# An expert layer behind a recurrence: one load moved behind a gather, one subtraction moved, idle matmuls added, one product taken apart

**Profiler page.** How to read it: one execution, slowest core, us unless ns; L and a number is a source line. 1 busy time by engine, 2 the same in 40 slices (tenths; PEclk the granted TensorE clock), 3 DMA queues, 4 the chain that set the end, 5 groups by cost and what they waited for, 6 DMA issues and landing times.

```text
span 1194.4 us, 36541 instructions
## 1 busy us (share of the span) xinstructions
PE 1070.4 (90%) x14208; PEld 977.7 (82%) x14208; DVE 838.2 (70%) x1742; ACT 516.9 (43%) x961; POOL 479.6 (40%) x478
## 2 busy tenths in 40 slices
PE   2799999999999722899999999999899999999996
PEld 1577877777777711899899899899899899899996
DVE  6899999999899775775774774774774774774221
ACT  6677777777777331323323323323323323323321
POOL 6677666776666433602402402402402402502500
PEclk8999999999999855999999999999999999999998
DMA  6333434333333343011021021021021021030000
GB/s 126 63 74 86 86 86 86 86 82 82 67 86 86 75 158 126 27 64 63 7 84 54 12 88 46 13 95 36 13 93 39 13 101 30 13 110 21 21 1 20
DMA packets 171793, 75.19 MB, mean 63 GB/s; under 512 B 148208, under 2 KB 166384, under 8 KB 171760
## 3 DMA queue, kind: packets, MB, share of 16 engines
q1 hardware_dynamic: 168688, 65.30, 21.1%
q0 software_dynamic: 3072, 9.44, 2.4%
HBM read 65.29 MB, written 9.44 MB: 63 GB/s over the span
## 4 chain that ended last, share of the span: by engine, by line
PE 53%; DVE 8%; issue 2%; POOL 0%; DMA 0%; ACT 0%; DVEq 0%; POOLq 0%; ACTq 0%
PE tb L1883 26%; PE acc L1546 6%; PE acc L1548 6%; PE acc L1547 6%; PE tb L1546 2%; PE tb L1547 2%; PE tb L1548 2%; DVE levels L1328 1%; PE ps_r L1464 1%; DVE hid_low L1737 1%; DVE thr L1272 1%; DVE slot L1280 1%; DVE lows L1330 1%; DVE level_rows L1325 0%; PE tb L1529 0%
## 5 line engine op out<-in xcount | busy, mean ns | idle before, releaser
L1721 ACT CAST ab_high<-ab 128x384 fp32r<-128x384 f32 x96 | 49.3, 513 | 226.8 <-DVE ab L1804 208.3
L1804 DVE TENSOR_TENSOR ab<-tb,a_sb 128x384 f32<-128x384 f32 x96 | 53.4, 556 | 100.1 <-PE tb L1883 94.7
L1594 POOL TENSOR_TENSOR w_low<-w1s,w_high 128x384 fp32r<-128x384 f32 x62 | 62.3, 1014 | 151.2 <-ACT w_high L1669 151.2
L1519 POOL DMA_INDIRECT xg<-x_rows,tok_next x24 | 23.9, 995 | 241.7 <-issue 208.0
L1883 PE MATMUL tb<-x_high,wb_high 128*128 128x384 f32 x288 | 99.6, 346 | 0.0
L1883 PE MATMUL tb<-x_high,wa_high 128*128 128x384 f32 x288 | 97.6, 339 | 0.0
L1546 PE MATMUL acc<-wo_high,ab_high 128*128 128x384 f32 x288 | 96.9, 336 | 0.4 <-DVE ab_low L1807 0.4
L1883 PE MATMUL tb<-x_high,wa_low 128*128 128x384 f32 x288 | 97.1, 337 | 0.0
L1548 PE MATMUL acc<-wo_high,ab_low 128*128 128x384 f32 x288 | 96.5, 335 | 0.0
L1547 PE MATMUL acc<-wo_low,ab_high 128*128 128x384 f32 x288 | 96.5, 335 | 0.0
L1883 PE MATMUL tb<-x_high,wb_low 128*128 128x384 f32 x288 | 96.4, 335 | 0.0
(11 more groups left out here) (296 smaller groups left out, 3079.9 us busy)
## 6 DMA issues: line engine op xcount, KB each, us to landing
w1s<-in_moe_w SPq DMA_DIRECT2D x8, 1536.0 KB, 6.4
w2s<-in_moe_w SPq DMA_DIRECT2D x8, 1536.0 KB, 10.1
a_re_in<-in_a_re SPq DMA_DIRECT2D x32, 192.0 KB, 3.1
a_im_in<-in_a_im SPq DMA_DIRECT2D x32, 192.0 KB, 3.6
qk<-in_q SPq DMA_DIRECT2D x26, 192.0 KB, 2.7
qk<-in_k SPq DMA_DIRECT2D x26, 192.0 KB, 3.2
vv<-in_v SPq DMA_DIRECT2D x48, 96.0 KB, 2.8
x_rows<-ysb SPq DMA_DIRECT2D x24, 192.0 KB, 2.6
```

Source lines behind the costliest of these rows:

```text
L1594: nc.gpsimd.tensor_tensor(w1p[1][:, f % NW1, :, :], w1_tile(f), w1p[0][:, f % NW1, :, :].bitcast(F32), ALU.subtract).then_inc(s["w1_low"], 1)
L1721: nc.scalar.copy(abp[0][:, f % 2, :], ab[:, f % 2, :]).then_inc(s["ab_high"], 1)
L1804: nc.vector.tensor_tensor(ab[:, f % 2, :], tb[(2 * f + 1) % 4][:, 0:CAP], a_sb[:, f % 2, :], ALU.mult).then_inc(s["ab_made"], 1)
```

**Timings so far.**

| what | before |
|---|---|
| median of 3 runs | 1199.14 us |
| profiled execution: its own time / its span | 1196.34 us / 1194.4 us |
| PE busy | 1070.4 us (90% of the span) |
| DVE / ACT / POOL busy | 838.2 / 516.9 / 479.6 us |
| routing of the first expert, alone | from 421 us to 459 us |
| loads of the first expert's weights issued (w1s, w2s) | at 453.60 and 454.09 us |
| first matmul of the first expert | at 474.44 us |
| PE waiting in the second layer for the low part of the hidden tile | 16.9 us in 21 waits |
| of these, from 580 to 690 us | 4.2 us in 6 waits, the longest 1.8 |

**Computes.**

```python
# 1. a gated recurrence over time, complex state 48x48 per head: x is 3072 rows of 384
# 2. experts: every expert gets exactly 384 of the 3072 tokens
logits = x @ w_gate                        # (3072, 8)
order = np.argsort(-logits.flatten())      # best (token, expert) pairs first
for idx in order:
    tok, e = idx // E, idx % E
    if assigned[tok] >= 0 or counts[e] >= cap: continue
    assigned[tok] = e; counts[e] += 1
for e in range(8):
    mask = assigned == e
    h = np.maximum(x[mask] @ w1[e], 0.0)   # 384x384 @ 384x1024
    out[mask] = h @ w2[e]                  # 384x1024 @ 1024x384
# 3. the same rows through a shared gated layer
return (out @ w_a) * (out @ w_b) @ w_out   # 384 -> 1536 -> 384
```

**Change tried.** Five edits. The load of the first expert's second weights (`w2s`) waits until GpSimd has issued the three token gathers. In every expert the low part of the last hidden tile (`hidden_low(p, 7)`) is put ahead of the piece that takes the fourth answer, instead of behind it. Sixteen matmuls on the resident `wo` go in between the first routing and the first transposes; they write a bank that nothing reads before it is overwritten. The tiles of the first layer use the four banks in another turn, and tile 0 waits part by part for the high and then the low part of x, where it waited for all of the low part. In the first routing one matmul pair starts on an earlier signal. GpSimd also waits for two low parts of w1 before it goes on with them.

```diff
@@ route_vector, alone
-            v.tensor_reduce(sure_p[:], sure[:], AX.X, ALU.add)
+            ins = v.tensor_reduce(sure_p[:], sure[:], AX.X, ALU.add)
+            if alone:
+                ins.then_inc(half_asked, 1)
@@ route_tensor
-        asked()
+        first_half()
         nc.tensor.matmul(ps_r[:, 0:E * G], tri[:], between[:]..., start=True, stop=False)
         if alone:
             nc.tensor.matmul(ps_r[:, 0:E * G]..., ones[:], to_each_g(sure_p[:]), start=False, stop=False)
+            asked()
@@ load_expert
         sp.wait_ge(s["w2_low"], after("w2_low", r, FT1, back=1))
+        if first:
+            sp.wait_ge(tokens_sent, 1)
         sp.dma_start(w2s[:], rows_of(w2)).then_inc(m_sem["w2_gathered"], 16)
@@ gpsimd
             gather_tokens(pool, 0)
+            pool.sem_inc(tokens_sent, 1)
             for i in range(EARLY_LOWS, EARLY_LOWS + MID_LOWS):
                 piece_low(i, homes[i])
+            pool.wait_ge(s["w1_low"], after("w1_low", 0, 2))
+            pool.sem_inc(pool_pass, 1)
             split_weights(0, 2)
@@ scalar and vector: the bank of tile f
-   tb[f % 4][:, 0:CAP]
+   tb[(f + 2) % 4][:, 0:CAP]
@@ vector, expert
                 hidden_low(p, 6)
                 next(pieces, None)
+                hidden_low(p, 7)
                 next(pieces, None)
-                hidden_low(p, 7)
                 for k in range(KT):
                     dve.wait_ge(s["x2_high"], after("x2_high", p, k + 1))
@@ tensor
+            for _ in range(WARM_UP):      # WARM_UP = 16
+                nc.tensor.matmul(tb[3][:, 0:HD], wo[0][:, 0, 0:P], wo[0][:, 0, :], start=True, stop=True)
             turn_x(pe, 0)
@@ tensor, hidden
-                    for k in range(KT):
-                        mm = three(tb[f % 4][:, 0:CAP], [w[:, f % NW1, k, :] for w in w1p], [x[:, k, :] for x in x2],
-                                   k == 0, k == KT - 1)
+                    bank = tb[(f + 2) % 4][:, 0:CAP]
+                    high, low = (w[:, f % NW1, :, :] for w in w1p)
+                    if f == 0:
+                        for k in range(KT):
+                            pe.wait_ge(s["x_high"], after("x_high", p, k + 1))
+                            nc.tensor.matmul(bank, high[:, k, :], x2[0][:, k, :], start=(k == 0), stop=False)
+                            nc.tensor.matmul(bank, low[:, k, :], x2[0][:, k, :], start=False, stop=False)
+                        for k in range(KT):
+                            pe.wait_ge(s["x_low"], after("x_low", p, k + 1))
+                            mm = nc.tensor.matmul(bank, high[:, k, :], x2[1][:, k, :], start=False, stop=(k == KT - 1))
+                    else:
+                        for k in range(KT):
+                            mm = three(bank, [high[:, k, :], low[:, k, :]], [x[:, k, :] for x in x2],
+                                       k == 0, k == KT - 1)
@@ tensor, expert
-                pe.wait_ge(s["x_low"], after("x_low", p, KT))
                 layers = [(hidden, 0)]
```

More of the change, by code:

```diff
@@ L50 @@
 FOUND_AT = 64
+WARM_UP = 16
 HALVES = (slice(0, G // 2), slice(G // 2, G))
@@ L1219, in experts @@
     sp_pass = sem("sp_pass")
+    tokens_sent = sem("tokens_sent")
     w_loaded = [sem(f"w_loaded{i}") for i in range(NRAW)]
@@ L1498, in experts, with load_expert @@
     off = lambda ap: bass.IndirectOffsetOnAxis(ap=ap, axis=0)
-    def load_expert(sp, r):
+    def load_expert(sp, r, first=False):
         sp.wait_ge(s["expert_found"], after("expert_found", r, 1))
@@ L1576, in _ @@
             sp.wait_ge(w_high, NPIECE)
-            load_expert(sp, 0)
+            load_expert(sp, 0, first=True)
             for n in range(2):
@@ L1702, in expert @@
                     act.wait_ge(s["h_summed"], after("h_summed", p, f + 1))
-                    nc.scalar.activation(hid[0][:, f % 2, :], tb[f % 4][:, 0:CAP], ACT.Relu).then_inc(s["h_high"], 1)
+                    nc.scalar.activation(hid[0][:, f % 2, :], tb[(f + 2) % 4][:, 0:CAP], ACT.Relu).then_inc(s["h_high"], 1)
                     if f + NW1 < FT1:
@@ L1736, in hidden_low @@
                 dve.wait_ge(s["h_high"], after("h_high", p, f + 1))
-                nc.vector.scalar_tensor_tensor(hid[1][:, f % 2, :], tb[f % 4][:, 0:CAP], 0.0,
+                nc.vector.scalar_tensor_tensor(hid[1][:, f % 2, :], tb[(f + 2) % 4][:, 0:CAP], 0.0,
                                                hid[0][:, f % 2, :].bitcast(F32), ALU.max, ALU.subtract
```

**After the run.** The changed kernel takes 1183.73 us (median of 4 runs, 1181.68 to 1188.91), against 1198.26 us for the kernel before in the same comparison. By the medians that is 14.5 us faster. The forecast was 1180.5 us, 18.6 us faster.

What follows compares the result with a forecast made beforehand. Two places were taken to bind: the wait for the token gather before the first expert, and TensorE's wait before each last second-layer tile. 6 + 9.6 + 3 = 18.6 us off 1199.1 gives 1180.5 us, between 1175 and 1187.

Steps and rivals of the forecast that it cites:

- The six experts in between: Last second-layer tile of each later expert but the last: 1.76 us wait removed, 1.6 us kept, times six, 9.6 us.
- The first expert: Wait of 2.85 us before its last second-layer tile and the 0.55 clock behind it: 3 us expected.
- The start: Token numbers to first second-layer tile: gather 4.3 us sooner, entry up to 3 us, less late second weights; 6 us.
- The wait for the second weights: First second-layer tile: second weights land at about 471.5 us, so it waits for their parts to about 473.6.
- The idle matmuls: Sixteen matmuls before the first expert, entered at clock 0.50: with the entry by parts, up to 3 us back.
- The strongest way to a slower kernel: Gather keeps its 6.4 us, second weights stall 3 us, late low parts cost 0.6 us net per expert: 1206 us; slower 0.02.

**Why the prediction was right in direction and range, and too large by 4 us.**

**The main cause.** Most of the time came from one moved line. In each expert that carries routing, TensorE stood 1.8 to 2.9 us before the last tile of the second layer, because the low part of its input (a 0.56 us subtraction on VectorE) lay behind a chain of 2.6 us that narrows the thresholds. The second expert before, with the chain from 592.43 to 594.99 us and the subtraction behind it, then the same expert after:

```profile
592.43 0.17 DVE L1315 SCALAR_TENSOR_TENSOR lacking<-ps_r,need 64x8 f32<-64x8 f32 x1 [1.57 <-PE ps_r L1464]
...
594.68 0.31 DVE L1272 TENSOR_SCALAR thr<-iota,steps,lows 128x64 f32<-128x64 f32 x1
595.12 0.56 DVE L1737 SCALAR_TENSOR_TENSOR hid_low<-tb,hid_high 128x384 fp32r<-128x384 f32 x1
```

```profile
586.64 0.56 DVE L1747 SCALAR_TENSOR_TENSOR hid_low<-tb,hid_high 128x384 fp32r<-128x384 f32 x1 [1.87 <-ACT hid_high L1713]
587.23 0.17 DVE L1317 SCALAR_TENSOR_TENSOR lacking<-ps_r,need 64x8 f32<-64x8 f32 x1
...
589.48 0.32 DVE L1274 TENSOR_SCALAR thr<-iota,steps,lows 128x64 f32<-128x64 f32 x1
```

With the subtraction ahead of the chain, all seven waits are gone. With this move alone in the kernel before, the kernel took 1187.39 us against 1199.19, ratio 0.9898, where the whole change gave 0.9884; in its trace the seven experts were 8.2 us shorter, against 10.4 us with the whole change.

**The six experts in between: right mechanism, 1.25 instead of 1.6 us each, 7.5 instead of 9.6 us.** The forecast took 1.76 us of wait and gave 0.2 us back for the low parts of the next input, which now come behind a chain that ends 0.6 us later. The part up to the shared layer became 2.0 us shorter (29.8 to 27.8), and the low parts gave back 0.6 us: from the first matmul of the shared layer to the next expert it took 59.15 us before and 59.74 us after. In the timeline after, of the first expert, the weight loads of TensorE name the wait, three times over:

```profile
500.26 1.49 DVE L1807 TENSOR_TENSOR x_low<-acc,x_high 128x384 fp32r<-128x384 f32 x3
...
500.87 0.19 PEld L1905 LDWEIGHTS tb<-x_low,wa_high 128*128 128x128 f32 x1 [0.44 <-DVE x_low L1807]
...
501.34 0.19 PEld L1905 LDWEIGHTS tb<-x_low,wa_high 128*128 128x128 f32 x1 [0.28 <-DVE x_low L1807]
...
501.80 0.19 PEld L1905 LDWEIGHTS tb<-x_low,wa_high 128*128 128x128 f32 x1 [0.28 <-DVE x_low L1807]
```

The three subtractions take about 0.5 us each and TensorE eats one in 0.17, so that a late first one makes the other two late as well. Putting these subtractions ahead of the chain removed exactly this wait, and the next low part on VectorE was late instead, with the shared part at 59.85 us. For the stretch behind the move VectorE's order of work sets the pace, and one position only hands the wait to the next. An expert was 88.9 us long and became 87.5, 1.4 us less. That makes 8.4 us for six; 7.5 were seen because two experts after, and one before, took 0.8 us more for a reason of its own, told below.

**The first expert: 2.3 instead of 3 us behind its first second-layer tile.** The forecast counted the wait before its last second-layer tile and the slow clock behind it. The wait of 2.85 us and the fall of the clock behind it are both gone: no stretch at 0.50 follows the rise at 472.7 us until the last matmuls of the kernel, where the kernel before had 0.55 over 3.8 us. From its first matmul to the last second-layer tile the first expert went from 30.99 to 27.28 us. But its part from the shared layer on grew from 59.49 to 61.48 us. One piece of that is the wait just shown. The other is new: the comparisons of the search on VectorE took 4.80 us for two where 1.8 us is their usual time, and TensorE waited 1.15 us for them.

```profile
501.26 1.86 POOL L1595 TENSOR_TENSOR wa_low<-w_raw,wa_high 128x768 fp32r<-128x768 f32 x1 [1.19 <-DMA w_raw<-in_moe_w_a]
501.67 4.80 DVE L1282 TENSOR_TENSOR slot<-best,thr 128x768 bf16<-128x768 f32 x2
503.39 2.26 POOL L1595 TENSOR_TENSOR wb_low<-w_raw,wb_high 128x768 fp32r<-128x768 f32 x1 [0.28 <-DMA w_raw<-in_moe_w_b]
...
506.52 0.47 PE L1468 MATMUL ps_r<-choice,slot 128*128 128x16 bf16 x12 [1.15 <-DVE slot L1282]
```

The two subtractions of GpSimd lie over nearly the whole of it. In the kernel before the same two comparisons started at 509.43 us, when the second of the two subtractions was within 0.4 us of its end, and took 1.23 and 0.95 us. With only the last low part moved they ran into the subtractions as well, took 2.54 and 2.62 us, and TensorE waited 1.4 us. So the earlier place of VectorE's work brought the two together.

**The start: about 3 instead of 6 us; this is the step that failed.** The forecast said that the gather waits for the second weights and starts at 461.2 us, 4.3 us sooner, once they go behind it, and that the start keeps this gain but for a wait for the late second weights. The first half is right in kind: the delay behind the token numbers fell from 6.58 to 3.54 us, 3.0 of the 4.3 us, and with the load put back in front it was 6.59 us again. Holding loads back brings it no lower: 3.7 us were left with no weight load running at all. The second half is wrong. The load was released after the first gather, not after the third, ran beside the other two, and made them take 6.0 us instead of 3.0; sent only after the gathers had landed, it left them at 3.3 us. So the last gather was in 12.3 us after the token numbers instead of 12.7. With the load back in front of the gathers the kernel took 1182.99 us, no slower than with it behind: this part of the change is worth nothing that can be measured. The wait for the second weights, which the forecast took off, did not come either: they landed at 469.7 us and not at 471.5.

What moved the start is, by the traces, the entry by parts. At the same late gather, with every other edit in place, the first matmul came 13.85 instead of 15.53 us after the token numbers, 1.7 us sooner; TensorE's wait of 1.84 us for the last low part of x before that matmul is gone, and the idle matmuls are at most 0.6 us of it. No run had the entry by parts alone. Counted to the first second-layer tile, the start gave 2.7 us behind the token numbers (20.86 to 18.14 us) and 0.3 us in the routing (38.10 to 37.77), which is 37.8 us in every trace with the earlier signal.

**The idle matmuls: wrong in size.** Up to 3 us were forecast for the clock and the entry by parts together. TensorE entered the first expert at 0.50 with them and without, and the clock rose 2.2 us after the first matmul in both traces (4.0 us after it in the kernel before). Without them the stages of the trace are 0.8 us longer at most; the whole time had the ratio 0.99, with them 0.9884, the intervals one over the other, which leaves some 3 us open either way.

**What was not in the sum.** Of the 14.6 us between the two traces, 1.5 us lie in the recurrence, which the change leaves alone. Without them, the stages that the change touches gave 13.1 us where 18.6 were forecast. That the measured gain came so near is in part luck: where the recurrence ends differs by 3.1 us over the eight traces.

**The strongest way to a slower kernel** did not come. It had the whole delay of the gather stay, the second weights stall the second layer by 3 us, and the late low parts cost each expert 0.6 us more than it gains. Of the delay 3.5 of 6.6 us stay; the second weights, sent at 461.50 us and not at 470, were in before TensorE needed them; and the late low parts did cost 0.6 us, but against 2.0 us gained.

**What to carry to other kernels.**

On an engine that works in program order, a short producer that another engine is about to need goes ahead of a long chain whose result is needed later; look for it where the waiting engine's longest wait names an operation far shorter than the wait. Then follow the order on to what lies behind the chain, and price it by the ratio of rates: a late row of three producers costs more than the delay of the first. A semaphore step behind indirect transfers in the issuing engine's queue does not say that they have been sent, and a transfer moved behind another must be followed to the point where both are needed.

**What the runs showed of the hardware.**

- **GpSimd can hold VectorE up, and 0.02 us decide whether it does.** In the second and third expert of the changed kernel the same threshold step meets the same subtraction of GpSimd:

```profile
580.74 1.15 DVE L1274 TENSOR_SCALAR thr<-iota,steps,lows 128x64 f32<-128x64 f32 x1
580.83 1.01 POOL L1607 TENSOR_TENSOR w_low<-w2s,w_high 128x384 fp32r<-128x384 f32 x1 [2.49 <-ACT w_high L1688]
```

```profile
669.04 0.32 DVE L1274 TENSOR_SCALAR thr<-iota,steps,lows 128x64 f32<-128x64 f32 x1
669.15 1.08 POOL L1607 TENSOR_TENSOR w_low<-w2s,w_high 128x384 fp32r<-128x384 f32 x1 [2.51 <-ACT w_high L1688]
```

  At 0.09 us before GpSimd's start the step takes 1.15 us and ends with GpSimd's; at 0.11 us before it, 0.32 us. Over the eight traces it took 1.15 or 1.16 us 15 times, 14 of them with a lead under 0.10 us. That is the 0.8 us by which an expert is 88.3 or 87.5 us long: of the seven traces with the moved line, two have it four times among the six experts in between, three have it twice and two never. It makes part of the scatter between runs. The Trainium skill, SBUF — State Buffer, section "SBUF: two separate sides", says that VectorE and GpSimd share a pair of ports under an exclusive lock: whichever starts first, a GpSimd operation or a VectorE operation in a two-port mode or with two SBUF inputs, has the pair for its whole instruction, and the other is blocked. The trace agrees that one waits the other out (1.15 us, up to the end of the 1.01 us of GpSimd). It does not agree on who was first: by its record VectorE started first both times. The two comparisons that took 4.80 us under GpSimd's subtractions look like the same thing; that is not shown.
- **A gather of 192 KB takes twice as long beside a weight load:** in the median of the first three 3.0 to 3.3 us with nothing beside it, 6.0 to 6.5 us with 1536 KB loads in flight (four traces of each kind); the first of the three, which started ahead of the load, took 3.9 to 4.4 us in the latter.
- **GpSimd's first indirect gather starts 3.5 to 3.8 us after its indices are ready with the DMA engines free or nearly so**, and 6.6 to 6.8 us after them with a weight load in front; the later gathers in the loop start 1.2 us after theirs.
- **A rise of the clock can be lost before it is used:** sixteen matmuls at 0.50 over 5.5 us brought it to 1.00, and it was back at 0.50 in the window from 466 to 470 us, before the expert's first matmul at 470.55; TensorE had been busy for 0.90 of the 4 us ahead of that. Without the sixteen it stayed at 0.50 all through the wait.
